# Staging and splitting the first MLP's weights differently, in a fused attention and two-MLP kernel

### What does this kernel compute?

```python
def _attn_ref(q, k, v, f_logit):
    f = 1.0 / (1.0 + np.exp(-f_logit))
    for t in range(S):
        state = f[:, :, t, :, None] * state + np.einsum('bhd,bhe->bhde', k[:, :, t], v[:, :, t])
        y[:, :, t] = np.einsum('bhd,bhde->bhe', q[:, :, t], state)

def _moe_ref(x, w_gate, w_val, w_out):
    gate = 1.0 / (1.0 + np.exp(-(x @ w_gate)))
    val = x @ w_val
    return (gate * val @ w_out)

def _moe2_ref(x, w_in, w_out):
    h = x @ w_in
    g = h * (1.0 / (1.0 + np.exp(-1.702 * h)))
    return (g @ w_out)
```

### Which lines change?

Slots: the stage holds three pieces and the idle tile `final` a fourth, so four pieces can be in flight. `w_lo` of pieces 1 to 11 is made by VectorE, in each block before the visit's own work; that of piece 0 by GpSimd, in three parts between the decays. ScalarE makes `w_hi` three blocks ahead. The groups are now 256, 256, five times 512. Eight visits come before the first block, five stand in group 0 (every second block), eight in each later group but the last. The visits before the MLP alternate between `att_ps` and two banks of `out_ps`, and wait for the visit two before them. The flag of the fallback path is made in two steps: VectorE's first reduction in block 4 of the second MLP, the rest in block 8, where before both stood in block 4 around a transpose that TensorE makes in block 6. The dummy products `keep_warm` change in number.

```diff
-    GROUPS1 = [(0, W)] + [(t, N) for t in range(W, TOK - W, N)] + [(TOK - W, W)]
+    GROUPS1 = [(0, W), (W, W)] + [(t, N) for t in range(2 * W, TOK, N)]
...
-    VISITS = [(0, None, None), (1, 0, None), (2, 1, 0), (3, 2, 1), (None, 3, 2), (None, None, 3), (4, None, None),
-              (5, 4, None)]
+    VISITS = [(0, None, None), (1, 0, None), (2, 1, 0), (3, 2, 1), (None, 3, None), (None, None, 2), (None, None, 3),
+              (4, None, None), (5, 4, None)]
...
-    BEFORE_MLP = 7
+    BEFORE_MLP = 8
...
+            for j in (0, 2, 4, 6, 8) if g == 0 else (0, 1, 3, 4, 5, 7, 8, 9):
...
-    AHEAD = 2
+    AHEAD = 3
...
+        def w1_staged(t):
+            at = t % 4 * PIECE1
+            return stage[:, at:at + PIECE1] if t % 4 < 3 else final[:, :, :].rearrange("p k t -> p (k t)")[:, 0:PIECE1]
...
+        def banks(v):
+            return out_ps[:, 0:2, :] if v < BEFORE_MLP - 1 and v % 2 else att_ps[:, :, :]
+
+        def visit_before(v):
+            return v - 2 if v < BEFORE_MLP - 1 else v - 1
...
# GpSimd
-                    if b.g == 0 and b.j + AHEAD < J1:
-                        split_w1(b.j + AHEAD)
...
# ScalarE
-                    wait(act, w1_split, t - 1)
+                    if t >= 4:
+                        wait_w1(act, t - 4)
...
# VectorE
+                def w1_second_part(t):
+                    piece = slice(t * PIECE1, (t + 1) * PIECE1)
+                    dve.wait_ge(w1_hi_done, t + 1)
+                    dve.tensor_tensor(w_lo[:, piece], w1_staged(t), w_hi[:, piece].bitcast(F32),
+                                      ALU.subtract).then_inc(w1_split, 1)
...
+                    if b.q < J1 and b.j + 2 < J1:
+                        w1_second_part(b.j + 2)
                     v = VISIT_AT.get((b.g, b.j)) if b.first_mlp else None
...
                     if b.group == NG1 and b.j == SPLIT_AT2:
+                        least_of_rows()
+                    if b.group == NG1 and b.j == SPLIT_AT2 + 4:
                         flag()
...
# TensorE
-                    keep_warm({1: 3, 2: 3, 3: 2, 5: 6, 6: 6}.get(v, 0))
+                    keep_warm({0: 3, 1: 6, 2: 6, 5: 6, 6: 6, 7: 12}.get(v, 0))
```

More of the change, by code:

```diff
@@ L60, in gla_moe_moe2 @@
     VISIT_AT = {}
+    first = BEFORE_MLP
     for g in range(NG1 - 1):
[L62 to L68, removed]
+        for j in (0, 2, 4, 6, 8) if g == 0 else (0, 1, 3, 4, 5, 7, 8, 9):
             VISIT_AT[g, j] = first
@@ L89, in wait @@
                 eng.wait_ge(s, value)
-        STAGED = 2 * PIECE1 // PIECE2
-        stage = sb("stage", [P, 2 * PIECE1])
-        w1_stage = stage[:, :].rearrange("p (s n) -> p s n", s=2)
+        STAGED = 3
+        stage = sb("stage", [P, 3 * PIECE1])
         w2_stage = stage[:, 0:STAGED * PIECE2].rearrange("p (s n) -> p s n", s=STAGED)
@@ L155, in gla_moe_moe2 @@
         y_moved = sems("y_moved", 2)
-        w1_loaded = sems("w1_loaded", 2)
+        w1_loaded = sems("w1_loaded", 4)
         w2_loaded = sems("w2_loaded", STAGED)
         w1_hi_done = sem("w1_hi_done")
+        w1_thirds = sem("w1_thirds")
         w1_split = sem("w1_split")
@@ L236, in __init__, with wait_w1 @@
                 self.in_group = slice(at, at + W)
+        def w1_staged(t):
+            at = t % 4 * PIECE1
+            return stage[:, at:at + PIECE1] if t % 4 < 3 else final[:, :, :].rearrange("p k t -> p (k t)")[:, 0:PIECE1]
+        def wait_w1(eng, t):
+            if t == 0:
+                eng.wait_ge(w1_thirds, 3)
+            else:
+                eng.wait_ge(w1_split, t)
+        def banks(v):
+            return out_ps[:, 0:2, :] if v < BEFORE_MLP - 1 and v % 2 else att_ps[:, :, :]
+        def visit_before(v):
+            return v - 2 if v < BEFORE_MLP - 1 else v - 1
         def state_before(u, c):
@@ L441, in _, with decay @@
                                    pattern=[[1, C]], channel_multiplier=-1).then_inc(consts_set, 1)
-                def decay(n):
+                def decay(n, part=None):
                     if n >= UNITS:
@@ L451, in decay @@
                     pool.tensor_tensor(q_dec[:, n % 4, :], q_raw[:, u.s, :], prod[:, u.s, :], ALU.mult).then_inc(q_dec_done, 1)
+                    if part is not None:
+                        split_w1(part)
                     pool.wait_ge(k_loaded[u.s], (u.uses + 1) * 32)
@@ L456, in decay, with split_w1 @@
                     pool.tensor_tensor(k_dec[:, u.s, :], k_raw[:, u.s, :], inv_prod[:, u.s, :], ALU.mult).then_inc(k_dec_done, 1)
[L458 to L463, removed]
+                def split_w1(part):
+                    third = PIECE1 // 3
+                    at = slice(part * third, (part + 1) * third)
+                    pool.wait_ge(w1_hi_done, 1)
+                    pool.tensor_tensor(w_lo[:, at], w1_staged(0)[:, at], w_hi[:, at].bitcast(F32),
+                                       ALU.subtract).then_inc(w1_thirds, 1)
                 def split_w2(t):
@@ L473, in _ @@
                 decay(1)
-                decay(2)
-                decay(3)
-                split_w1(0)
+                decay(2, 0)
+                decay(3, 1)
+                split_w1(2)
                 decay(4)
-                split_w1(1)
                 decay(5)
@@ L495, in load_w1 @@
                 def load_w1(t):
-                    wait(act, w1_split, t - 1)
-                    act.dma_start(w1_stage[:, t % 2, :], w1[:, t * PIECE1:(t + 1) * PIECE1]).then_inc(w1_loaded[t % 2], 16)
+                    if t >= 4:
+                        wait_w1(act, t - 4)
+                    act.dma_start(w1_staged(t), w1[:, t * PIECE1:(t + 1) * PIECE1]).then_inc(w1_loaded[t % 4], 16)
                 def w1_first_part(t):
-                    act.wait_ge(w1_loaded[t % 2], 16 * (t // 2 + 1))
-                    act.copy(w_hi[:, t * PIECE1:(t + 1) * PIECE1], w1_stage[:, t % 2, :]).then_inc(w1_hi_done, 1)
+                    act.wait_ge(w1_loaded[t % 4], 16 * (t // 4 + 1))
+                    piece = slice(t * PIECE1, (t + 1) * PIECE1)
+                    act.copy(w_hi[:, piece], w1_staged(t)).then_inc(w1_hi_done, 1)
                 def w2_first_part(t):
@@ L535, in take_y @@
                     act.copy(y_t[:, u.s, :].rearrange("p (c r t) -> p c r t", c=BLOCKS, r=SIDES),
-                             att_ps[:, :, Y_COL:Y_COL + BLOCKS * C].rearrange("p r (c t) -> p c r t", c=BLOCKS)).then_inc(y_taken, 1)
+                             banks(out_visit[n])[:, :, Y_COL:Y_COL + BLOCKS * C].rearrange("p r (c t) -> p c r t", c=BLOCKS)).then_inc(y_taken, 1)
                 def x_first_part(group):
@@ L549, in x_first_part @@
                         act.copy(x_hi[:, group % 2, k, 0:n], x_raw[:, k, 0:n]).then_inc(x_hi_done, 1)
+                forget(0)
                 load_w1(0)
+                forget(1)
                 load_w1(1)
-                forget(0)
-                forget(1)
                 take_k(0)
                 forget(2)
+                load_w1(2)
                 take_k(1)
@@ L559, in _ @@
                 forget(3)
+                load_w1(3)
+                take_k(2)
                 take_y(0)
-                take_k(2)
-                load_w1(2)
+                take_k(3)
                 take_y(1)
-                take_k(3)
+                w1_first_part(1)
                 forget(4)
-                w1_first_part(1)
                 take_y(2)
@@ L569, in _ @@
                 forget(5)
+                w1_first_part(2)
                 take_k(4)
-                load_w1(3)
+                load_w1(4)
                 x_first_part(0)
@@ L600, in _ @@
                             w1_first_part(b.j + AHEAD)
-                        if b.j + AHEAD + 2 < J1:
-                            load_w1(b.j + AHEAD + 2)
+                        if b.j + 5 < J1:
+                            load_w1(b.j + 5)
                     if b.first_mlp and b.g < NG1 - 1 and b.j == SPLIT_AT1:
@@ L660, in _ @@
                 dve.memset(floor[:, :, :], SAFE_PRODUCT).then_inc(gaps_set, 1)
-                dve.memset(att_ps[:, :, Y_COL:Y_COL + BLOCKS * C], 0.0).then_inc(gaps_set, 1)
+                for ps in (att_ps, out_ps):
+                    dve.memset(ps[:, 0:2, Y_COL:Y_COL + BLOCKS * C], 0.0).then_inc(gaps_set, 1)
                 def prepare(n):
@@ L682, in mask, with new_states @@
                     dve.tensor_tensor(scores[:, n % 2, :, :, :],
-                                      att_ps[:, :, 0:BLOCKS * C].rearrange("p i (c t) -> p i c t", c=BLOCKS),
+                                      banks(v)[:, :, 0:BLOCKS * C].rearrange("p i (c t) -> p i c t", c=BLOCKS),
                                       causal[:, :].unsqueeze(1).unsqueeze(1).to_broadcast([P, PAIR, BLOCKS, C]),
                                       ALU.mult).then_inc(scores_masked, 1)
-                def new_states(n):
+                def new_states(n, v):
                     u = Unit(n)
@@ L692, in new_states @@
                     dve.tensor_tensor(after.rearrange("p (c r) e -> p r c e", r=SIDES),
```

(28 more changed lines are left out.)

8 lines of the change are left out of this document (3 added, 5 removed).

### What did one profiled run look like?

The page is one execution under the profiler, slowest core; times in us unless marked ns, Lnnn a source line. Parts: engine busy times, 40 slices in busy tenths (PEclk is TensorE's granted clock), DMA queues, the critical chain, the costliest instruction groups (busy, mean ns, idle before and its releaser), DMA issues.

```text
span 1025.1 us, 17700 instructions
## 1 busy us (share of the span) xinstructions
PE 966.2 (94%) x7157; PEld 803.2 (78%) x7157; DVE 486.2 (47%) x864; ACT 303.4 (30%) x620; POOL 133.5 (13%) x134
## 2 busy tenths in 40 slices
PE   6767589999999999999999999899999999999997
PEld 4656578888888888888878898788888888888886
DVE  7645445555655555565432353334344343343433
ACT  2232322232222223222222254323333332233232
POOL 4334321111111111111000074000000000000000
PEclk8778899999999999999999999999999999999999
DMA  5333412112211211221101143001010010100000
GB/s 144 104 110 104 112 34 60 50 47 70 59 42 51 59 52 46 71 60 38 41 16 44 61 129 121 1 1 62 1 62 1 1 62 1 39 24 0 32 1 33
DMA packets 44006, 52.33 MB, mean 51 GB/s; under 512 B 8465, under 2 KB 33809, under 8 KB 43921
## 3 DMA queue, kind: packets, MB, share of 16 engines
q1 hardware_dynamic: 42192, 44.07, 15.0%
q10 hardware_dynamic: 1728, 7.08, 2.3%
HBM read 36.96 MB, written 9.44 MB: 45 GB/s over the span
## 4 chain that ended last, share of the span: by engine, by line
PE 83%; DVE 2%; ACT 1%; POOL 1%; issue 1%; DMA 0%; ACTq 0%; DVEq 0%
PE up_ps L909 15%; PE up_ps L911 15%; PE up_ps L910 15%; PE out_ps L909 11%; PE out_ps L911 11%; PE out_ps L910 11%; PE att_ps L902 2%; PE att_ps L869 1%; PE att_ps L891 1%; PE att_ps L881 1%; PE turn_ps L849 1%; DVE act_lo L769 0%; POOL w_lo L469 0%; DMA stage<-w 0%; DVE x_lo L717 0%
## 5 line engine op out<-in xcount | busy, mean ns | idle before, releaser
L909 PE MATMUL up_ps<-x_hi,w_hi 128*128 128x512 f32 (+1 forms) x792 | 299.1, 378 | 34.5 <-ACT act_f L583 28.5
L911 PE MATMUL up_ps<-x_hi,w_lo 128*128 128x512 f32 (+1 forms) x792 | 297.2, 375 | 0.0
L910 PE MATMUL up_ps<-x_lo,w_hi 128*128 128x512 f32 (+1 forms) x792 | 297.1, 375 | 0.0
L909 PE MATMUL out_ps<-act_hi,w_hi 128*128 128x512 f32 (+1 forms) x540 | 208.5, 386 | 4.2 <-DVE act_lo L769 4.0
L911 PE MATMUL out_ps<-act_hi,w_lo 128*128 128x512 f32 (+1 forms) x540 | 203.4, 377 | 0.0
L910 PE MATMUL out_ps<-act_lo,w_hi 128*128 128x512 f32 (+1 forms) x540 | 203.1, 376 | 0.0
L909 PEld LDWEIGHTS up_ps<-x_hi,w_hi 128*128 128x128 f32 x792 | 153.7, 194 | 61.9 <-POOL w_lo L462 34.8
L769 DVE TENSOR_TENSOR act_lo<-act_f,act_hi 128x512 fp32r<-128x512 f32 (+1 forms) x180 | 123.1, 684 | 118.5 <-ACT act_hi L589 118.5
L589 ACT CAST act_hi<-act_f 128x512 fp32r<-128x512 f32 (+1 forms) x180 | 106.5, 592 | 237.1 <-DVE act_f L762 160.5
L910 PEld LDWEIGHTS up_ps<-x_lo,w_hi 128*128 128x128 f32 x792 | 154.0, 194 | 25.4
L911 PEld LDWEIGHTS up_ps<-x_hi,w_lo 128*128 128x128 f32 x792 | 153.7, 194 | 25.5
(11 more groups left out here) (52 smaller groups left out, 539.4 us busy)
## 6 DMA issues: line engine op xcount, KB each, us to landing
stage<-w ACTq DMA_DIRECT2D x12, 576.0 KB, 3.7
stage<-w SPq DMA_DIRECT2D x16, 384.0 KB, 3.4
f_raw<-f_t SPq DMA_DIRECT2D x96, 48.0 KB, 1.9
q_raw<-q_t SPq DMA_DIRECT2D x96, 48.0 KB, 1.9
k_raw<-k_t SPq DMA_DIRECT2D x96, 48.0 KB, 1.9
v_raw<-v_n SPq DMA_DIRECT2D x48, 96.0 KB, 2.2
x_raw<-x_dram SPq DMA_DIRECT2D x6, 768.0 KB, 4.7
out_t<-final SPq DMA_DIRECT2D x18, 256.0 KB, 2.3
```

What stands on the lines that cost most here:

```text
L909: pe.matmul(dst, w_hi[:, at:at + P], m_hi, start=first, stop=False)
L910: pe.matmul(dst, w_hi[:, at:at + P], m_lo, start=False, stop=False)
L911: return pe.matmul(dst, w_lo[:, at:at + P], m_hi, start=False, stop=last)
```

### How fast was the old version?

| what | value |
|---|---|
| median of 3 runs | 1027.92 us |
| the profiled execution: its own time / its span | 1026.85 us / 1025.1 us |
| TensorE (PE) busy | 966.2 us (94%) |
| VectorE (DVE), ScalarE (ACT), GpSimd (POOL) busy | 486.2, 303.4, 133.5 us |
| one unit's reciprocal on VectorE | 1753 ns mean |
| `act_lo` of 128x512 on VectorE | 684 ns mean (a few smaller ones among them) |
| `w_hi` of 128x1152 on ScalarE (at 14.5 us) | 1.16 us |
| one visit in the stretch 146 to 155 us | 1.68 us of the chain |

### Did it help?

New time over old: 0.957, so faster.

The changed kernel takes 984.10 us, the median of 4 runs (981.36 to 985.69); the kernel before takes 1028.01 us beside it. The ratio is 0.957, 95% interval 0.955 to 0.960: 44 us less.

The account below looks back on a forecast made before the run. TensorE was taken to bound the kernel nearly everywhere except group 0 of the first MLP. Prologue 37, group 0 58, group 1 56 and the rest 837 less 3 us gave a 985 us span; with time outside it, 987 us, range 975 to 1004.

Parts of the forecast that it names:

- The sum by stages: Whole kernel: prologue 37 us, group 0 58, group 1 56, the rest 837 less 3 for the flag; span 985 us.
- Group 0: First MLP's first group: from 104 us to 58 us, with VectorE's work 48 us and TensorE's 47 us, both near full.
- The new small group 1: First MLP: 52 us of TensorE work, 56 us with some waits for VectorE; replaces the small last group.
- The rest: All after group 1: 837 us, less 3 us for the flag; 512-column groups carry 32 visits instead of 36, 7 us less.
- the small last group: Last group of the first MLP before the change: taken off at 39 us, replaced by the small group 1.
- the flag: Second MLP: its stall is TensorE's 2.7 us wait for act_lo; the change saves 3 us.
- The prologue: Before the first MLP: 37 us, as alternating banks save about 1 us.
- VectorE's price for a piece of the remainder: w_lo on VectorE in group 0: about 1.5 us a piece, scaled from 0.68 us for 512 elements.
- The way to a slower kernel: Groups 0 and 1: VectorE paces at over 9 us a block, TensorE at low clock, time 1035 us; chance of slower 0.02.
- The reading of the chain: Group 0: GpSimd makes w_lo (2.86 us) after k_dec, which waits for VectorE's reciprocal; about 50 us are waits and low clock.

### Why was the prediction right?

**The main cause.** The gain comes from the first group of the first MLP (group 0), which went from 104.4 to 56.4 us. Two waits held TensorE up there, one hidden by the other. The first was ScalarE's: it stood 54.2 us, in 8 waits, at the issue of the next weight transfer, because its slot was free only once GpSimd had made the weights' remainder, and GpSimd did that behind the attention's key scaling, which waits for VectorE's reciprocal. ScalarE's next instruction, a sigmoid that TensorE's next block needs, waited behind the issue: TensorE was idle up to 4.7 us at a time and ran its next products 0.21 us apart instead of 0.12. With four slots alone the kernel took 1003.5 us, 24 us less. With two slots and only the issue moved to GpSimd's stream it took 1003.7 us. So the slots mattered as a way to keep a compute engine from standing at an issue, and not as room: ScalarE then waited 0.8 us for the weights' data. The Trainium skill, page "DMA: Bandwidth & Descriptors", section "Anatomy of one DMA — SWDGE (gpsimd) path", says of a transfer that any semaphore wait happens on the issuing sequencer before dispatch. The section is about transfers that GpSimd issues; the trace agrees for ScalarE's, whose next instructions waited 54.2 us in all.

The second wait was TensorE's own, for the remainders: 15.4 us with four slots alone, 17.9 us with the issue moved. The rest of the change took it away: group 0 lasted 83.5 us with four slots alone, 72.4 us with all of the change but the groups, and 56.4 us with five visits in it in place of nine. That last step is worth 7 us of time and not 16, because the four visits stand in later groups now.

**The sum by stages held, in part by luck.** Group 0 was forecast at 58 us from VectorE's and TensorE's work (48 and 47 us) and took 56.4; VectorE was busy 49.3 us of it, TensorE 50.0. The new small group 1 was forecast at 56 us and took 56.6. These two are the forecast's own merit. The rest was forecast at 834 us and took 830.1: the small last group had been taken off at 39 us, but it had filled 42.0 us (579.5 to 621.5), and the flag gave more than its 3 us. The prologue was forecast 3.3 us too short. That these two errors nearly cancel is luck, and it brings the span to within 2 us. VectorE's price for a piece of the remainder, scaled to 1.5 us from 512 elements, was 1.35 us. The way to a slower kernel, VectorE as the pacemaker at over 9 us a block, did not come: with its 49.3 us over 12 blocks it had about 4.1 us a block.

**The flag.** The 2.7 us wait in the second MLP was read as VectorE standing at the fallback flag; worth 3 us in the sum. VectorE did stand there, 3.5 us, for a transpose that TensorE makes two blocks later. With the two-step flag alone the kernel took 1023.6 us, 4.4 us less (2.4 to 4.9 us by the interval of the ratio, so 3 us is not excluded). The trace of before shows what may be the difference: behind the wait five products were 0.43 us apart in place of 0.23, and nine took 3.5 us in place of 2.1.

**The prologue was mis-sized.** It was forecast to shorten from 38.1 to 37 us, because the visits alternate between two tiles; in the profiled execution it grew to 40.3. Part of that is scatter: three other kernels with the same prologue had their first product at 38.1, 39.2 and 40.1 us, none at 37. One thing that the forecast left out is shown. The weight transfers had moved closer together with the transfers of q and k: q of unit 2 was used 6.5 us after its issue, where 3.2 us were enough once the weight transfers came later. With these later, and with dummy products moved, the first product came at 35.6 us and the kernel took 979.2 us, 5 us less. The dummy products put 2.9 us in front of each of two visits, but moving them alone gave 983.0 us and a first product at 38.1 us, both within the scatter. With all visits in one tile the numbers were 986.1 and 40.9 us; so no run shows the 1 us that the alternation was to save.

**The reading of the chain was only partly right.** The prediction said that each piece of weights hangs behind a visit, and took the move of the remainder to VectorE as the cure. In the kernel before, TensorE waited for the remainders directly only once, 4.7 us. The way through ScalarE's issue was in the trace and was not read. It shows in the parts: the remainder on VectorE alone gave 21 us (1006.5 us), not the whole, and four slots alone 24 us (1003.5 us). The new groups alone gave 12 us (1016.0 us), the flag 4. The sum, 61 us, is more than the 44 of all together, because each part shortened the same waits. The forecast came out all the same since it sized group 0 by the work of its engines, and the change happened to remove both waits.

**On which engine the remainder is made mattered little in the end.** With the remainders of pieces 1 to 11 put back on GpSimd, now ahead of the key scaling and not behind it, and with four slots kept, the kernel took 987.0 us, 3 us more by the medians, and group 0 60.2 us in place of 56.4. VectorE was freed of 13.5 us and the stage was still longer: its state updates grew from 269 to 552 ns and its activation remainders from 444 to 622 ns, because the two engines hold each other up; what shows that is told at the end.

### What carries over to other kernels?

When a compute engine is idle, look at what stands in front of its next instruction in its own program: a transfer's issue that waits for a free buffer stops everything behind it, and the cure is a free slot by the time of the issue, or another engine to issue it. Parts of a change that attack the same chain do not add up: size the whole by what each engine has to do in the stage, which here was right to 4 us in each of the three stages of the MLPs, and include the prologue's transfers in it. Before a difference of 1 or 2 us in a trace is called a gain, look how far the same stage differs between kernels that share it: the unchanged prologue here took 38.1 to 40.3 us.

### What did the runs show of the hardware?

In these runs VectorE's instructions with two operands in SBUF were held up while GpSimd ran one that reads SBUF. In the kernel with four slots alone a 128x256 subtraction on VectorE took 2.20 us instead of 0.44, and ended 0.3 us after GpSimd's 2.65 us instruction. With two unneeded additions a block on GpSimd (27 us of it from 38 to 110 us) VectorE's 128x1152 subtraction grew from 1.35 to 1.89 us, the 128x256 one from 0.44 to 0.74 us, group 0 from 56.4 to 64.2 us, and the kernel was 11 us slower (995.5 us). With memsets of the same total time (27 us) both kept their lengths (1.35 and 0.43 us) and the kernel took 984.3 us. VectorE's product that makes `act_f` (sigmoid times value), which takes one operand from PSUM, stayed at 0.41 to 0.42 us in all of them. The Trainium skill, page "SBUF — State Buffer", section "Who interferes with whom", states this: a VectorE instruction with two SBUF inputs contends with a GpSimd instruction that reads SBUF, not with one that only writes it, over a shared read interface and an exclusive lock. The traces agree, with the additions and with the memsets. It works the other way round too: GpSimd's scaling of keys, 0.73 us alone, took 1.73 us where it met VectorE's 1.35 us subtraction in the prologue (33.6 us in the changed kernel), and 0.72 us at the same place when that subtraction was GpSimd's own.

The same subtraction of 128x1152 elements takes 2.62 us on GpSimd and 1.35 us on VectorE. An engine that is idle most of the time can thus still be the wrong place for work: GpSimd was busy 10 of 57 us in group 0, and with the remainders given to it group 0 took 60.2 us in place of 56.4.
